# Powers for q from the decay table's first row, and a gate product with stationary gate columns

**Profile.** The page is one execution under the profiler, slowest core; times in us unless marked ns, Lnnn a source line. Parts: engine busy times, 40 slices in busy tenths (PEclk is TensorE's granted clock), DMA queues, the critical chain, the costliest instruction groups (busy, mean ns, idle before and its releaser), DMA issues.

```text
span 450.4 us, 8424 instructions
## 1 busy us (share of the span) xinstructions
PE 433.2 (96%) x3069; PEld 389.3 (86%) x3070; DVE 260.3 (58%) x437; ACT 192.4 (43%) x318; POOL 84.7 (19%) x99
## 2 busy tenths in 40 slices
PE   6899995999999999999999997999999999999997
PEld 6788874999999898989898987988898899889985
DVE  5786968656566574748392928983546055434401
ACT  1145441617181818172636327882446144433300
POOL 6257721203132222313141410000000000000000
PEclk9899998899999999999999999999999999999999
DMA  8999971363929291929383517200100100000001
GB/s 304 405 408 409 381 259 45 121 226 99 367 70 381 66 393 54 385 77 351 115 328 138 163 35 276 111 0 25 47 2 0 47 25 0 23 23 23 1 23 47
DMA packets 27435, 70.40 MB, mean 156 GB/s; under 512 B 3152, under 2 KB 3152, under 8 KB 27408
## 3 DMA queue, kind: packets, MB, share of 16 engines
q1 hardware_dynamic: 22432, 57.68, 34.8%
q0 software_dynamic: 2816, 9.18, 5.4%
q10 hardware_dynamic: 2160, 3.18, 1.9%
HBM read 59.27 MB, written 10.75 MB: 155 GB/s over the span
## 4 chain that ended last, share of the span: by engine, by line
PE 89%; DVE 4%; POOL 2%; issue 1%; DMA 1%; ACT 1%; POOLq 0%; DVEq 0%; SPq 0%; ACTq 0%
PE bank L1097 25%; PE bank L1098 25%; PE bank L1099 25%; PE bank L986 2%; PE bank L1038 2%; PE bank L974 2%; PE bank L1108 2%; POOL wl L415 2%; PE bank L1018 1%; PE bank L1167 1%; PE bank L1045 1%; PE bank L1030 1%; PE bank L1000 1%; DMA y_dram<-y_sb,y_slots 1%; DMA y_early<-y_dram 1%
## 5 line engine op out<-in xcount | busy, mean ns | idle before, releaser
L833 DVE TENSOR_TENSOR wl<-raw,wh 128x1024 fp32r<-128x1024 f32 x64 | 73.4, 1218 | 2.1 <-ACT wh L515 2.1
L1097 PE MATMUL bank<-xh,wh 128*128 128x256 f32 x256 | 72.5, 283 | 0.0
L1099 PE MATMUL bank<-xh,wl 128*128 128x256 f32 x256 | 72.4, 283 | 0.0
L1098 PE MATMUL bank<-xl,wh 128*128 128x256 f32 x256 | 72.4, 283 | 0.0
L515 ACT ACTIVATE wh<-raw 128x1024 fp32r<-128x1024 f32 x64 | 61.6, 1055 | 1.1 <-issue 1.1
L1097 PE MATMUL bank<-wh,hh 128*128 128x512 f32 x128 | 50.6, 396 | 0.0
L1098 PE MATMUL bank<-wl,hh 128*128 128x512 f32 x128 | 49.9, 390 | 0.0
L1099 PE MATMUL bank<-wh,hl 128*128 128x512 f32 x128 | 49.9, 390 | 0.0
L1097 PEld LDWEIGHTS bank<-xh,wh 128*128 128x128 f32 x256 | 49.1, 192 | 0.4 <-DVE xl L817 0.2
L1098 PEld LDWEIGHTS bank<-xl,wh 128*128 128x128 f32 x256 | 49.1, 192 | 0.3
L828 DVE COPY y_sb<-bank 128x512 f32<-128x512 f32 x16 | 11.1, 693 | 65.9 <-PE bank L1099 65.9
(11 more groups left out here) (174 smaller groups left out, 812.2 us busy)
## 6 DMA issues: line engine op xcount, KB each, us to landing
raw<-in_w_dram SPq DMA_DIRECT2D x64, 512.0 KB, 6.9
qk_sb<-in_qk_dram SPq DMA_DIRECT2D x12, 512.0 KB, 7.4
kv_sb<-in_kv_dram SPq DMA_DIRECT2D x12, 512.0 KB, 6.5
x_dram<-keep ACTq DMA_DIRECT2D x12, 256.0 KB, 6.0
out_dram<-keep SPq DMA_DIRECT2D x12, 256.0 KB, 2.0
keep<-y_dram SPq DMA_DIRECT2D x9, 256.0 KB, 5.6
raw<-in_w_k_dram SPq DMA_DIRECT2D x4, 512.0 KB, 6.7
raw<-in_w_v_dram SPq DMA_DIRECT2D x4, 512.0 KB, 6.1
```

Source lines behind the costliest of these rows:

```text
L833: dve.tensor_tensor(parts[1 - p][1][:, c, :], raw[:, c, :], parts[1 - p][0][:, c, :].bitcast(F32), ALU.subtract).then_inc(s["part_l"], 1)
L1097: pe.matmul(ps, lhsT=a_high, rhs=b_high, start=start, stop=False)
L1098: pe.matmul(ps, lhsT=a_high, rhs=b_low, start=False, stop=False)
L1099: return pe.matmul(ps, lhsT=a_low, rhs=b_high, start=False, stop=stop)
```

**Old kernel.**

| | before |
|---|---|
| median of 3 runs | 454.27 us (452.87 to 457.58) |
| profiled execution | 452.22 us, span 450.4 us, granted clock 0.989 |
| PE (TensorE) busy | 433.2 us (96%) |
| DVE (VectorE) busy | 260.3 us (58%) |
| ACT (ScalarE) busy | 192.4 us (43%) |
| POOL (GpSimd) busy | 84.7 us (19%) |
| chain that ended last | PE 89%, DVE 4%, POOL 2% |

**Task.**

```python
# 1. attention with decay, 8 heads of 64
for b in range(nb):                       # blocks of the sequence
    intra = einsum('bhic,bhjc->bhij', qb, kb) * Dmask     # lam ** (i - j), lower half
    intra = einsum('bhij,bhjd->bhid', intra, vb)
    inter = einsum('bhid,bhde->bhie', qb * lam_pow, kv_state)   # lam ** (i + 1)
    out[:, :, sl] = intra + inter
    kv_state = lam_block * kv_state + einsum('bhsd,bhse->bhde', kb * rev_pow, vb)
# 2. experts: 8 of them, 512 -> 1024 -> 512
logits = x @ w_gate                       # [tokens, 8]
local_gate = sigmoid(x @ w_local)         # under 0.5: take the argmax, else the expert of the token before
out = softmax(logits)[e] * (relu(x @ w1[e]) @ w2[e])
# 3. channel mix of x and the token before
out = sigmoid(xr @ w_r) * (relu(xk @ w_k) ** 2 @ w_v)
```

**Change tried.** The powers for q are no longer built by doubling on VectorE. Two products with one row of contraction spread the decay table's first row over 64 partitions each, and VectorE multiplies the result by lam, straight after the first chunk's scores. The scaling of q for chunk 1 moves ahead of the new state. The gate's product is turned round for chunks 0 to 10: the gate's columns, padded to 32, are stationary in four column tiles, x moves, and the four partial sums land in four groups of 32 partitions of one bank. ScalarE copies them to SBUF, and one product with a matrix of 0 and 1 adds them and gives the logits by token. It comes one chunk later, and so does the copy of the logits. Chunk 11 keeps the old product. GpSimd makes the 0/1 matrix from the identity.

```diff
@@ -55,6 +55,7 @@
     UNITS_MAX = N // PAIR + E
     COLS = 2 * (UNITS_MAX + 1)
     CH_LATE = 2
+    GW = P // KD
     CH = KD + KF // 2
     FIRST = 1
     PARTS = FIRST + CH_LATE
@@ -152,7 +153,9 @@
         slots, same, iota_tok = lay(
             TEMP + 16384, REST, ("slots", [P, COLS], U32), ("same", [P, E * NT]), ("iota_tok", [P, NT, E]))
         ident = sb("ident", [P, P])
-        wg_sb = sb("wg_sb", [P, KD, E + 1])
+        wg_sb = sb("wg_sb", [P, KD, GW])
+        fold = sb("fold", [P, E + 1])
+        parts_g = sb("parts_g", [P, P])
         mu_sb = sb("mu_sb", [P, 2, KD])
         omu_sb = sb("omu_sb", [P, 2, KD])
         lam_sb = sb("lam_sb", [P, 3 * HP])
@@ -206,8 +209,8 @@
 
 
         names = ("lam_in decay_done ident_rows_done ident_done zeros_done wg_in"
-                 " mu_in omu_done qs_done scores_ps AT_done kdec_done update_ps"
-                 " dstate_done state_done o_ps keep_done xT_done x_ps x_stored logits_ps logits_done"
+                 " mu_in omu_done powers_ps powers_done qs_done scores_ps AT_done kdec_done update_ps"
+                 " dstate_done state_done o_ps keep_done xT_done x_ps x_stored logits_ps logits_done gate_ps gate_done fold_done"
                  " iotas_done dve_step code_done code_ps run_done run_ps onehot_done upto_done place_ps exp_in exp_done"
                  " row_done value_done slot_row_done early_col_done slot_col_done early_slots_ps early_slots_done slots_ps slots_done x_slots_done y_slots_done num_done"
                  " plan_done half_plan_done raw_in raw_late half_done part_h part_l first_l"
@@ -377,6 +380,12 @@
                                pattern=[[-1, P]], channel_multiplier=1).then_inc(s["ident_done"], 1)
             pool.affine_select(out=ident_rows, in_=by(zrows[:, :], HP), compare_op=ALU.not_equal, fill=1.0, base=0,
                                pattern=[[0, HP], [-1, P]], channel_multiplier=1).then_inc(s["ident_rows_done"], 1)
+            pool.wait_ge(s["ident_done"], 1)
+            for a in range(1, KD):
+                rest = ident[:, a * GW:a * GW + E + 1]
+                pool.tensor_tensor(out=fold[:, :], in0=ident[:, 0:E + 1] if a == 1 else fold[:, :], in1=rest, op=ALU.add).then_inc(s["fold_done"], 1)
+                pool.wait_ge(s["fold_done"], a)
+
             def iota(out, pattern, base, step):
                 pool.iota(out, pattern=pattern, base=base, channel_multiplier=step,
                           allow_small_or_imprecise_dtypes=True).then_inc(s["iotas_done"], 1)
@@ -485,9 +494,16 @@
                 act.wait_ge(s["keep_done"], FIRST + t + 1)
                 act.dma_start(x_dram[t * P:(t + 1) * P, :], keep[:, t, :]).then_inc(s["x_stored"], 16)
 
+            def gate_copy(t):
+                act.wait_ge(s["gate_ps"], t + 1)
+                if t > 0:
+                    act.wait_ge(s["logits_ps"], t)
+                act.activation(parts_g[:, :], psS1[:, 0:P], ACT.Copy).then_inc(s["gate_done"], 1)
+
             for t in range(NT):
                 xT_copy(t)
                 if t > 0:
+                    gate_copy(t - 1)
                     keep_copy(t - 1)
                 if t - 2 in range(CH):
                     first_high(t - 2)
@@ -678,12 +694,9 @@
 
             def q_powers():
 
-                link(dve.tensor_copy(qscale[:, :, 0:1], lam_sb[:, 0:HP].unsqueeze(2)))
-                n = 1
-                while n < P:
-                    link(dve.tensor_tensor(qscale[:, :, n:2 * n], qscale[:, :, 0:n],
-                                           qscale[:, :, n - 1:n].to_broadcast([P, HP, n]), ALU.mult))
-                    n *= 2
+                dve.wait_ge(s["powers_ps"], 1)
+                dve.tensor_tensor(qscale, by(psX[:, :], HP), lam_sb[:, 0:HP].unsqueeze(2).to_broadcast([P, HP, P]), ALU.mult).then_inc(s["powers_done"], 1)
+                dve.wait_ge(s["powers_done"], 1)
 
             def decayed_scores(t):
                 for a in range(2):
@@ -722,23 +735,25 @@
 
             dve.wait_ge(s["decay_done"], 2)
             decayed_scores(0)
+            q_powers()
             for t in range(NT):
                 if t + 1 < NT:
                     decayed_scores(t + 1)
+                if t == 0:
+                    scale_q(1)
                 if hands_on(t):
                     if has_state(t):
                         old_state(t)
                     new_state(t)
-                if t == 0:
-                    q_powers()
-                if t + 1 < NT and has_state(t + 1):
+                if t > 0 and t + 1 < NT and has_state(t + 1):
                     scale_q(t + 1)
-                if t > 0:
-                    logits_copy(t - 1)
+                if t > 1:
+                    logits_copy(t - 2)
             dve.wait_ge(s["mu_in"], 16)
             dve.tensor_scalar(omu_sb[:, :, :], mu_sb[:, :, :], -1.0, 1.0, ALU.mult, ALU.add).then_inc(s["omu_done"], 1)
             dve.memset(tile_max[:, 0:1], 0.0)
             link(dve.memset(tcum[:, 0:1], 0.0))
+            logits_copy(NT - 2)
             logits_copy(NT - 1)
             dve.wait_ge(s["logits_done"], FIRST + NT)
             dve.wait_ge(s["zeros_done"], 2)
@@ -1031,22 +1046,44 @@
                                        start=False, stop=True, skip_group_check=True)
                 mm.then_inc(s["o_ps"], 1)
 
+            def gate_parts(t):
+                pe.wait_ge(s["xT_done"], t + 1)
+                if t > 0:
+                    pe.wait_ge(s["gate_done"], t)
+                for a in range(KD):
+                    mm = pe.matmul(psS1[a * GW:(a + 1) * GW, 0:P], lhsT=wg_sb[:, a, :], rhs=xT[t % 2][:, a, :], start=True, stop=True,
+                                   tile_position=(0, a * GW))
+                mm.then_inc(s["gate_ps"], 1)
+
+            def fold_logits(t):
+                pe.wait_ge(s["gate_done"], t + 1)
+                pe.wait_ge(s["logits_done"], FIRST + t)
+                pe.matmul(psL[:, 0:E + 1], lhsT=parts_g[:, :], rhs=fold[:, :], start=True, stop=True).then_inc(s["logits_ps"], 1)
+
             def x_logits(t):
                 pe.wait_ge(s["xT_done"], t + 1)
                 pe.wait_ge(s["logits_done"], FIRST + t)
                 for a in range(KD):
-                    mm = pe.matmul(psL[:, 0:E + 1], lhsT=xT[t % 2][:, a, :], rhs=wg_sb[:, a, :], start=(a == 0), stop=(a == KD - 1))
+                    mm = pe.matmul(psL[:, 0:E + 1], lhsT=xT[t % 2][:, a, :], rhs=wg_sb[:, a, 0:E + 1], start=(a == 0), stop=(a == KD - 1))
                 mm.then_inc(s["logits_ps"], 1)
 
             def x_transposes(t):
                 if t >= 1:
                     pe.wait_ge(s["keep_done"], FIRST + t)
+                else:
+                    pe.wait_ge(s["powers_done"], 1)
                 for a in range(KD):
                     mm = pe.transpose(psX[:, a * P:(a + 1) * P], xT[t % 2][:, a, :], ident[:, :])
                 mm.then_inc(s["x_ps"], 1)
 
             scores(0)
+            pe.wait_ge(s["decay_done"], 2)
+            one = decay[0:1, 0, 0, 0:1].to_broadcast([1, DH])
+            for a in range(2):
+                mm = pe.matmul(psX[DH * a:DH * (a + 1), :], lhsT=one, rhs=flat(decay[0:1, a, :, :]), start=True, stop=True)
+            mm.then_inc(s["powers_ps"], 1)
             pe.wait_ge(s["wg_in"], 16)
+            pe.wait_ge(s["fold_done"], KD - 1)
             for t in range(NT):
                 if t + 1 < NT:
                     scores(t + 1)
@@ -1056,8 +1093,11 @@
                 if has_state(t):
                     from_state(t)
                 if t > 0:
-                    x_logits(t - 1)
+                    if t > 1:
+                        fold_logits(t - 2)
+                    gate_parts(t - 1)
                     x_transposes(t - 1)
+            fold_logits(NT - 2)
             x_logits(NT - 1)
             x_transposes(NT - 1)
 
@@ -1265,7 +1305,7 @@
         "kv": _np.concatenate([by_token(k), by_token(v)], axis=2),
         "lam2": _np.concatenate([_np.repeat(lam.reshape(h // 2, 2).T, d, axis=0),
                                  _np.broadcast_to(lam.reshape(h // 2, 2).T.reshape(1, h), (P, h))], axis=1),
-        "w_gl": small.reshape(2, 2, 2, d, -1).transpose(1, 3, 2, 0, 4).reshape(P, -1),
+        "w_gl": _np.pad(small.reshape(2, 2, 2, d, -1).transpose(1, 3, 2, 0, 4).reshape(P, 4, -1), ((0, 0), (0, 0), (0, 32 - small.shape[1]))).reshape(P, -1),
         "w1": inputs["moe_w1"],
         "w2": inputs["moe_w2"],
         "mu": mu.reshape(2, -1, P).transpose(2, 0, 1).reshape(P, -1),
```

**After the run.** Run time went down by 0.88%.

The changed kernel takes 450.51 us in the median of 15 runs (449.91 to 452.59) against 454.27 us before (452.87 to 457.58): 3.8 us less, a ratio of 0.9912 with a 95% interval of 0.9891 to 0.9933. The forecast was 448.2 us, with a range of 444.8 to 452.0.

A forecast was written before the change was run, and what follows sets the result against it. The prediction took TensorE to set the pace of the twelve attention chunks, standing behind VectorE at the start. It summed 1.5 + 5.7 - 0.7 - 0.5 = 6.0 us gained, giving 448.2 us, 8 in 10 between 444.8 and 452.0.

The forecast's parts named there:

- 1.5 us for the powers: Start of the attention stage: without VectorE's doubling series, the first state products come near 14.8 us instead of 16.3, gaining 1.5 us.
- 5.7 us for the gate: Attention chunks: four column-tiled products (0.22 us) plus fold (0.25 us) replace 0.99 us, saving 0.5 us in each of 11 chunks.
- 1.2 us for waits: Attention stage: losses taken off the gain, 0.7 us around the second batch's restart and 0.5 us in the tail.
- one more wait: Tail of the attention stage: TensorE waits once more for VectorE before the last gate product, costing 0.5 us.
- The 0.7 us that the prediction took off around the second batch's restart: Attention chunks: GpSimd's decayed k keeps a chunk from going much under 4.1 us, losing about 0.7 us at the restart.
- all on the path: Behind the attention stage: the whole 6.0 us reaches the end, since the experts there are bound by TensorE.
- The rival of the prediction: Gate: column tiles run serially at 0.25 us each, 1.25 us a chunk with fold, ending near 456 us; no separate chance.

**Why the time fell by 3.8 us and not by 6.**

**The main cause.** The gain comes from the powers. With the new powers alone the kernel took 449.1 us against 453.9 us of the kernel before on the same chip, and 449.45 against 453.36 us on another: 4.8 and 3.9 us less, as much as or more than the whole change's 3.8 us. The new gate, which was meant to save on every chunk, costs 1.5 us on top of them (450.95 against 449.45 us side by side), because what it saves is lost by the end of the attention stage and TensorE's clock is then halved in the planning stage. With eight idle-filling transposes in the tail, and nothing else changed, the clock stayed whole there and the whole change took 447.7 us, 3.2 us less.

**The time fell into the forecast range in part by luck.** The forecast added 1.5 us for the powers and 5.7 us for the gate and took off 1.2 us for waits, 6.0 us in all. The powers gave more than twice their term and the gate on top of them cost time, so the two errors point in opposite directions. The gain of 0.9% lies within 1%, where the forecast had put a chance of 0.25.

**The powers were sized at 1.5 us; alone they gave 3.9 to 4.8 us.** The mechanism was right: VectorE's series of small multiplications, 2.9 us from its start to the scaling of q, stood in front of the first products with the state, and TensorE waited 1.9 us for q. That wait is gone, since the products now follow at once on those within the chunk. They came at 13.4 us, where 14.8 us was forecast and 16.3 us was measured before; 1.0 us of that is not the change's, for the second chunk's scores had started that much later in the profile of the kernel before. The rest is the clock, for which the sum had no term. Behind the wait the granted clock fell to a mean of 0.66 between 17.5 and 22.5 us; with the powers alone it stayed at 1.00. So the last logits are copied at 65.4 us before and at 61.4 and 60.8 us with the powers alone: 1.9 us of the difference is the wait, 1.0 to 1.2 us the earlier start, and 1.0 to 1.5 us the chunks behind. One profile of the kernel before does not settle how much of this comes in every run: in a variant of it with half of the first expert's early weight loads and the same doubling, TensorE waited 1.3 us for q, the clock stayed whole and the last logits were copied at 62.1 us. With the doubling the clock fell behind the wait in two profiles of three. With the new powers it fell between 12.5 and 25 us in none of six, though in one of the six it had fallen before, to 0.52 between 10 and 12.5 us.

**The gate was sized at 0.5 us a chunk; it saves 0.22 us.** A chunk takes 4.44 us instead of 4.66 us. Most of the error is in a count. The prediction priced the four column-tiled products at 0.22 us, from sixteen products within the chunk in 0.88 us, 0.055 us each. But an fp32 product leaves two records in the trace: the four old gate products stand as eight, and the sixteen are eight products, at 0.11 us each. The gate's row had been divided by products, the other by records. With the right count the four come to 0.44 us, and the saving to 0.99 - 0.44 - 0.25 = 0.30 us a chunk, 3.3 us in all instead of 5.7 us. Measured, the column tiles took 0.35 us, the fold 0.32 instead of 0.25 us, and the transposes behind them 0.59 us instead of 0.49. That the transposes take longer goes with eleven idle stretches in their weight loads, 2.2 us in all, that they did not have behind the old product; the folds' loads have 1.7 us in ten, but so had those of the old gate product. The Trainium skill ("TensorEngine Tiling (Array Packing)", Key Properties) says that changing the tiling mode drains TensorE. By that rule the trace agrees in part: there is 0.2 us of idle before the transposes' loads, which now follow a change of tile shape, but mostly none before those of the state's update, which follow one too.

**At the end of the attention stage the gate's saving did not add up.** Eleven chunks at 0.22 us are 2.4 us, and the tail has one more wait, 0.42 us, for VectorE's copy; the prediction had put 0.5 us for that. Alone the gate was 2.3 us ahead at the copy of the last logits, 0.4 us of it from an earlier start. On top of the powers nothing was left: the copies start at 61.4 and 60.8 us with the powers alone and at 60.6 and 61.0 us with both. The two profiles of the whole change lost it in different ways. In the first the scores waited three times for the load of q and k, 1.1 us in all, while the loads moved some 412 GB/s. In the second they did not wait for loads, but the clock had fallen between 10 and 12.5 us and chunk 3's scores (the first chunk is 0) started at 16.7 us against 15.3 us with the powers alone; from there to the last chunk's scores it was 1.5 us quicker, 35.15 against 36.66 us. So the saving was there, and made good for a late start. That loads set the end is not shown: with half of the first expert's weights left out of the early loads, the kernel took 450.1 us, within 0.4 us of the whole change, and its last logits came no earlier. That run started its chunks 0.8 us later, so it settles only that lighter loads alone do not bring the end forward. The 0.7 us that the prediction took off around the second batch's restart was too much: TensorE waited there 0.4 us for GpSimd's decayed k before and 0.5 us with the gate.

**The step that failed most was "all on the path".** The prediction let everything behind the attention stage move forward with it. Between the copy of the last logits and the first expert product lie 17.8 us in the kernel before and 17.9 to 18.1 us with the powers alone, but 20.0 and 19.5 us with the whole change. In these stretches TensorE runs fillers in order with the few products of the plan; at half clock eight fillers take 1.97 us instead of 1.09 us and the plan's products come after them. The clock fell behind two short idle stretches of TensorE, 0.42 and 0.69 us; with both filled it stayed at 1.00 until 70 us and the distance was 17.9 us again. This is shown for the two together. The one of 0.69 us goes with both outcomes: the powers alone have it too and kept a whole clock behind it, while the kernel before with half of the early loads has only that one, and its clock fell to means of 0.81 and 0.51 in the two stretches of 5 us from 60 us on. The one of 0.42 us is the change's own; what it does by itself was not tried. Of the 1.6 to 2.2 us, 0.7 lie ahead of the first tokens' slots (9.45 us from the last logits in both profiles of the whole change, 8.7 to 8.8 us before, with the powers alone and with the fillers). The other 0.9 to 1.4 us lie behind them. There 0.85 us is idle time of TensorE between VectorE's last step on the gathered tokens and the first expert product (1.2 us instead of 0.3), for which the profile names no wait. In one of the two profiles the later landing of the first tokens' gather cost another 0.5 us, in the other next to nothing. The fillers took that back as well, but by what path is open: with the gate alone the slots came late too, 10.0 us, and the part behind them took the usual 9.2 us. The Trainium skill ("TensorE: Matmul & The Clock Gate", Part 1, What's actually happening) says that half clock is the default and activity lifts it, and that the monitor runs freely, so that the moment varies from run to run. By that rule fillers should help, and the trace agrees: mean clocks of 0.976 to 0.989 in the twelve runs of the whole change beside them, 0.991 or 0.992 in all six with fillers.

**What the medians hold beyond the profiles.** The kernel before varies more (450.3 to 454.7 us in one set of runs) than the powers alone (448.5 to 449.7 us beside it). Its profiled execution had a whole clock in the planning stage until 75 us; the variant with half of the early weight loads had it near half between 64 and 70 us, and took 454.5 us in the median. An estimate from the mean clocks, counting half clock as 0.5: 0.992, as in most runs of the powers alone, is about 7 us at half clock, and 0.981 to 0.985, as in most runs of the kernel before, is 14 to 17 us. So part of what the powers gain in the median is that more of the runs keep their clock; how large that part is was not measured by itself. The gate's 3.0 us when put in alone, more than the 2.3 us of its stage, stays open in the same way. So does a part of the fillers' 3.2 us: they took the whole change to 1.7 us under the powers alone, though the last logits and the first expert product stand at the same times in the two profiles, and what they would give the powers alone was not tried.

**The rival of the prediction** had the column tiles run one behind the other for 1.25 us a chunk with the fold, ending near 456 us. It did not happen: they took 0.67 us with the fold.

**What to carry to other kernels.**

Time taken off a stage that TensorE bounds is only kept if the stage behind it starts in the same state: compare the distance between two fixed events behind the change, here the last logits and the first expert product, and look at the granted clock there first. Before a row is divided into a price for each product, count the products in the program: here sixteen records were eight fp32 products, and the gate's saving was put at 0.52 us a chunk where the same rows, rightly counted, give 0.30. A tiled product's price must also be read with its neighbours, since 0.1 us a chunk was lost in the transposes behind the tiles. Where a tail has short idle stretches of TensorE ahead of a latency-bound stage, filling them is worth a run: eight transposes gave 3.2 us here.

**What was not expected of the hardware.**

- Short idle stretches could matter: with idle stretches of 0.42 and 0.69 us in the tail the granted clock had a mean of 0.82 and 0.84 over the next two stretches of 5 us, and 1.00 in both with the stretches filled.
- The gather of the first tokens could land slower: the two gathers' median from issue to landing was 4.1 us in the profile of the whole change and 3.9 us in the second one, and 4.1 us in the changed kernel with half of the early loads, against 3.4 to 3.5 us in the profiles of the kernel before, of the powers alone, of the gate alone and of the fillers. No run isolates it.
- The read of the experts' results back from memory took 2.66 us in the profile of the kernel before and 4.1 to 4.8 us in the other kernels' profiles. The kernel before with half of the early loads, which has nothing of the change, took 4.30 us, so the change is not needed for it. It did not carry to the end either: with the gate alone the read took 4.19 us and the distance from the first expert product to the end was 367.3 us, against 367.2 us before.
